# ScalarE issues the expert loop's next weights and layer 1's tail weights, in place of SyncE

## The edit

ScalarE gets a `before_expert` that issues the loop's weights for the next expert, after the same waits as before. In layer 1 it also issues the weights of tails 5, 6 and 7 and of the first loop expert, between the relus of tail steps 2 and 3. SyncE keeps the row loads and the paddings, and in layer 0 the tail weights and the first expert's weights.

```diff
 # SyncE
                 def load_first_expert():
                     sp.wait_ge(order_ready, m + 1)
-                    if m == 0:
-                        sp.wait_ge(L.tile_done, 2)
-                    else:
-                        w1_used(3)
-                        w2_used(3)
-                        w1_used(4)
-                        w2_used(4)
+                    sp.wait_ge(L.tile_done, 2)
...
                 else:
-                    next_w1(5, 0)
-                    next_w2(5, 0)
                     load_tails(3)
-                    next_w1(6, 1)
-                    next_w2(6, 1)
-                    next_w1(7, 2)
-                    next_w2(7, 2)
                     load_tails(4)
-                    load_first_expert()
...
                 def before_expert(pair, par, pairs):
-                    e = sp.value_load(plan[m][0:1, EXPERT, bass.ds(2 * pair + par, 1)], min_val=0, max_val=E - 1)
-
-                    def do():
-                        hold(sp, L.w1_split, 2 * pair + (par + 1))
-                        hold(sp, L.w2_split, 2 * pair + (par + 1))
-                        at = nc.s_assert_le(2 * pair + (par + 1), E - 1)
-                        after = sp.value_load(plan[m][0:1, EXPERT, bass.ds(at, 1)], min_val=0, max_val=E - 1)
-                        load_weights(sp, m, after, 1 - par)
-
-                    unless_last(sp, pair, par, pairs, do)
-                    return e
+                    return sp.value_load(plan[m][0:1, EXPERT, bass.ds(2 * pair + par, 1)], min_val=0, max_val=E - 1)
 # ScalarE, in the tails, after the relu of step n, quarter i
+                        if m == 1 and (n, i) in ((2, 0), (2, 2)):
+                            if i == 0:
+                                act.wait_ge(L.tail_half_done, 1)
+                            else:
+                                act.wait_ge(L.tile_done, 2)
+                            load_tail_w1(act, m, 5 + i // 2)
+                            load_tail_w2(act, m, 5 + i // 2)
+                        if m == 1 and (n, i) == (3, 0):
+                            act.wait_ge(L.tile_done, 3)
+                            act.wait_ge(order_ready, m + 1)
+                            load_weights(act, m, act.value_load(plan[m][0:1, EXPERT, 0:1], min_val=0, max_val=E - 1), 0)
+                        if m == 1 and (n, i) == (3, 2):
+                            load_tail_w1(act, m, 7)
+                            load_tail_w2(act, m, 7)
 # ScalarE, in the loop
+                def before_expert(pair, par, pairs):
+                    def do():
+                        hold(act, L.w1_split, 2 * pair + (par + 1))
+                        hold(act, L.w2_split, 2 * pair + (par + 1))
+                        at = nc.s_assert_le(2 * pair + (par + 1), E - 1)
+                        e = act.value_load(plan[m][0:1, EXPERT, bass.ds(at, 1)], min_val=0, max_val=E - 1)
+                        load_weights(act, m, e, 1 - par)
+
+                    unless_last(act, pair, par, pairs, do)
...
-                each_tile(act, m, lambda *a: None, body, tile, big, (None, behind))
+                each_tile(act, m, before_expert, body, tile, big, (None, behind))
```

## The computation

```python
def _moe2_ref(x, w_gate, w_output_gate, w1, w2):      # x: 10112 x 256
    logits = x @ w_gate
    e_idx = np.argmax(logits, axis=1)
    ...
    for e in range(E):
        mask = e_idx == e
        h = np.maximum(x[mask] @ w1[e], 0.0)
        ye = h @ w2[e]
        out[mask] = gate_w[mask, None] * eom[mask, e, None] * ye
```

## The kernel as it stood

| | |
|---|---|
| time, median of 3 runs | 1380.35 us (1380.13 to 1381.87) |
| profiled execution, its own time | 1381.11 us |
| its span | 1379.3 us |
| mean granted TensorE clock, share of full speed | 0.964 |
| TensorE matmul busy | 1268.0 us (92%) |
| VectorE busy | 726.6 us (53%) |
| ScalarE busy | 491.8 us (36%) |
| GpSimd busy | 327.5 us (24%) |
| HBM, read and written over the span | 101 GB/s |

### Its profile

How to read it: one execution, slowest core, us unless ns; L and a number is a source line. 1 busy time by engine, 2 the same in 40 slices (tenths; PEclk the granted TensorE clock), 3 DMA queues, 4 the chain that set the end, 5 groups by cost and what they waited for, 6 DMA issues and landing times.

```text
span 1379.3 us, 28427 instructions
## 1 busy us (share of the span) xinstructions
PE 1268.0 (92%) x10126; PEld 1239.0 (90%) x10127; DVE 726.6 (53%) x2528; ACT 491.8 (36%) x1171; POOL 327.5 (24%) x461
## 2 busy tenths in 40 slices
PE   7997844979999999999999984899999999999996
PEld 6887744969999999999999984799999999999996
DVE  5677871245655655655555652144444455444454
ACT  5556851223232333433233321222323343332343
POOL 1005773112122121212212122122222222222222
PEclk9998986989999999999999996999999999999998
DMA  8755556761111111111111136611111131111130
GB/s 305 286 204 200 195 197 228 273 235 40 39 39 46 32 47 39 40 39 39 43 35 47 35 119 242 223 33 43 46 46 46 46 103 42 46 46 43 43 107 28
DMA packets 75222, 137.57 MB, mean 100 GB/s; under 512 B 8836, under 2 KB 54799, under 8 KB 74160
## 3 DMA queue, kind: packets, MB, share of 16 engines
q1 hardware_dynamic: 54336, 92.68, 20.4%
q0 software_dynamic: 12288, 31.74, 6.2%
q10 hardware_dynamic: 8560, 12.68, 2.6%
HBM read 101.02 MB, written 38.57 MB: 101 GB/s over the span
## 4 chain that ended last, share of the span: by engine, by line
PE 77%; DMA 3%; SPq 1%; issue 1%; POOL 1%; DVE 1%; ACTq 0%; POOLq 0%; ACT 0%; DVEq 0%
PE ps L1515 32%; PE ps L1500 32%; PE ps L1409 3%; PE ps L1455 3%; PE ps L1423 2%; DMA x_in<-dispatched 2%; PE ps L1446 2%; PE ps L1416 1%; POOL dispatched L627 1%; DMA x_in_even<-dispatched 1%; DMA dispatched<-y_out,y_pos_i 0%; DMA dispatched<-pad_rows 0%; SPq L493 0%; SPq L414 0%; SPq L492 0%
## 5 line engine op out<-in xcount | busy, mean ns | idle before, releaser
L869 ACT ACTIVATE h_hi<-ps 128x256 fp32r<-128x256 f32 x624 | 240.0, 385 | 635.3 <-PE ps L1500 624.2
L1515 PE MATMUL ps<-w_hi,h_hi 128*128 128x256 f32 x1248 | 362.5, 290 | 0.0
L1267 DVE SCALAR_TENSOR_TENSOR h_lo<-ps,h_hi 128x256 fp32r<-128x256 f32 x624 | 264.0, 424 | 186.4 <-ACT h_hi L869 175.4
L1500 PE MATMUL ps<-xT_hi,w_hi 128*128 128x256 f32 x1248 | 358.5, 287 | 1.4 <-DVE w_lo L998 1.2
L1515 PE MATMUL ps<-w_hi,h_lo 128*128 128x256 f32 x1248 | 352.7, 283 | 0.0
L1515 PE MATMUL ps<-w_lo,h_hi 128*128 128x256 f32 x1248 | 352.7, 283 | 0.0
L1500 PE MATMUL ps<-xT_hi,w_lo 128*128 128x256 f32 x1248 | 351.3, 281 | 0.0
L1500 PE MATMUL ps<-xT_lo,w_hi 128*128 128x256 f32 x1248 | 351.0, 281 | 0.0
L1515 PEld LDWEIGHTS ps<-w_lo,h_hi 128*128 128x128 f32 x1248 | 238.8, 191 | 0.0
L1515 PEld LDWEIGHTS ps<-w_hi,h_lo 128*128 128x128 f32 x1248 | 238.6, 191 | 0.0
L1515 PEld LDWEIGHTS ps<-w_hi,h_hi 128*128 128x128 f32 x1248 | 238.4, 191 | 0.0
(11 more groups left out here) (220 smaller groups left out, 1674.7 us busy)
## 6 DMA issues: line engine op xcount, KB each, us to landing
x_in<-dispatched SPq DMA_DIRECT2D x80, 264.0 KB, 2.7
raw<-in_moe_w_dram SPq DMA_DIRECT2D x16, 1024.0 KB, 7.5
arena<-in_moe_w_dram SPq DMA_DIRECT2D x12, 1024.0 KB, 11.3
arena<-in_q_dram SPq DMA_DIRECT2D x13, 640.0 KB, 4.9
arena<-in_k_dram SPq DMA_DIRECT2D x13, 640.0 KB, 6.1
v_sb<-in_moe_w_dram SPq DMA_DIRECT2D x6, 1024.0 KB, 5.1
v_sb<-in_v_dram SPq DMA_DIRECT2D x4, 1280.0 KB, 7.5
v_sb<-in_v_dram SPq DMA_DIRECT2D x4, 1152.0 KB
```

The costliest lines, as they stand in the source:

```text
L869: nc.scalar.activation(h_hi[:, c, :], h_ps(c, SUB * P), ACT.Relu).then_inc(h_hi_ready[c], 1)
L1267: V.scalar_tensor_tensor(h_lo[:, c, :], h_ps(c, SUB * P), 0.0, h_hi[:, c, :], op0=ALU.max, op1=ALU.subtract).then_inc(h_ready[c], 1)
L1500: last = T.matmul(h_ps(c, SUB * P), w1_halves[w][:, par, d, c * P:(c + 1) * P], x_halves[x][:, d, :], start=(d == 0 and at == 0), stop=(d ...
L1515: last = T.matmul(y_ps[:, s * C:(s + 1) * C], h_halves[h][:, c, s * P:(s + 1) * P], w2_halves[w][:, par, c, :], start=(c == 0 and at == 0) ...
```

## Measured

Run time went down by 1.2%.

The kernel after takes 1365.0 us (median of 4, 1364.36 to 1366.29), beside 1381.11 us for the kernel before in the same runs: a ratio of 0.9882, 95% interval 0.9865 to 0.9899, or 16 us (1.2%) less. The profiled execution has a span of 1363.1 us, and its granted clock is 0.971 of full speed, against 0.964 before.

A forecast was written before the change was run, and what follows sets the result against it. TensorE was taken to set the pace in the expert loop, with gaps at the end of each layer's tails; 17.9 us saved less 3 for issuing gave about 15 us, or 1365.3 us, range 1360 to 1373 us.

The forecast's parts named there:

- The rows are issued some 4 us earlier in layer 0 and 9 us earlier in layer 1: End of each layer's tails: first loop tile's rows issued once their buffer is free, 4 and 9 us earlier.
- Both waits vanish, worth 8.2 and 5.3 us: End of each layer's tails: TensorE's waits for first loop tile's rows disappear, 8.2 us in layer 0, 5.3 in layer 1.
- The slow matmuls behind them vanish too, 2.2 us in each layer: Matmuls after the row waits, slowed by a lower clock, return to full pace, saving 2.2 us per layer.
- The sum of 17.9 us: Both layers' tail ends: row waits plus slow matmuls, 8.2 + 2.2 and 5.3 + 2.2, about 17.9 us saved.
- Issuing in front of the first relus of layer 0 costs about 2 us: Layer 0's loop start: two more transfers issued on ScalarE before its already late first relu add about 2 us.
- Issues between the relus of layer 1's tails, 1 us: Layer 1's tails: eight weight issues on ScalarE between relus may cost 1 us.
- The twelve later expert changes cost nothing: Later expert changes in the loop: ScalarE's issues counted as 0, since VectorE's splits and output scaling come no earlier.
- The other side: 14 issues that each hold the relus for 2 us, 28 us: Expert loop: 14 issues each delay relus and TensorE 2 us, 28 against 17.9, about 1390 us; slower given 0.05.
- the 3 us allowed for issuing: ScalarE's added issuing: about 2 us at layer 0's loop start and 1 us in layer 1's tails, subtracted from 17.9.

## Review

### Why the prediction was right

The main cause: at the start of each layer's loop the first tile's rows stood behind two megabytes of weights of the second expert on SyncE's queue, and TensorE waited for them, 8.16 us in layer 0 and 5.34 us in layer 1. The change takes the weights off that queue, both waits are gone in the trace after, and the kernel takes 1365.0 us instead of 1381.11. That the order of the issues is enough, without a second queue, is shown: with everything left on SyncE, and only the first tile's rows issued ahead of the next expert's weights, the kernel took 1364.31 us. In layer 0 these rows then landed 6.0 us after their issue, where they had taken 15.1 us behind the weights, and the stretch from the tails' first transposes to the loop's first matmul took 61.97 us, against 61.34 with the change and 73.07 before; in layer 1 it took 51.76 us, against 49.17 and 58.00.

The Trainium skill says of transfers issued by several engines ("Trainium Kernel Development and Optimization", section Key Constraints) that they run on the same 16 DMA engines, and that using several "only saves the sequencer's issue time". The run just told agrees in that SyncE alone did about as well. What a second queue gives by itself is not shown: in the kernel after, ScalarE issues the second expert's weights 20 us after the rows in layer 0 and 15 us after them in layer 1, when the rows have landed.

Point by point:

- *The rows are issued some 4 us earlier in layer 0 and 9 us earlier in layer 1.* Counted from each layer's first tails transposes it is 2.6 us and 9.0 us; in layer 0 most of the wait went because the rows landed sooner, not because they were issued sooner.
- *Both waits vanish, worth 8.2 and 5.3 us.* Right: no wait is left at either place where the first tile's rows are transposed.
- *The slow matmuls behind them vanish too, 2.2 us in each layer.* Right: 16 matmuls went from 5.94 to 3.62 us, and 32 from 9.43 to 7.07. The granted clock was 0.60 over 288.8 to 294.7 us before and 1.00 over the same work after; in the wait itself, over 283.8 to 286.5 us, it was 0.50, the lower of the two levels (1.2 GHz). The slow matmuls came again in layer 1 of a kernel that moves only layer 1's tail weights to ScalarE: there the wait was 3.75 us, and the 32 matmuls took 8.76 us.
- *The sum of 17.9 us.* Somewhat low: the two stretches from the tails to the loop lost 11.7 and 8.8 us, 20.6 in sum. About half of the rest can be named: 0.4 us of another wait for rows in layer 1, and transposes that take 0.60 instead of 1.12 us in each layer. The rest stays open.
- *Issuing in front of the first relus of layer 0 costs about 2 us.* The mechanism was right, the size was off: this term of the sum measured 4.8 us. The first loop tile took 18.75 us instead of 14.00, and with the issue put behind that tile's relus it took 14.96. The two issues, with the instructions around them, held the relu by about 3 us, TensorE waited 2.0 us for `h_lo`, the low part that VectorE makes after the relu, and then its granted clock fell to 0.51 over 293.2 to 296.7 us, which by an estimate from these two numbers cost another 1.7 us. The prediction had counted the first of these only. About 1 us is something else that it had not counted: without the old wait, TensorE arrives before VectorE has split the weights and scaled the last tail's output, and waits 1.2 us for that output (`y_sb`); VectorE was busy without a gap over 283.8 to 286.5 us.
- *Issues between the relus of layer 1's tails, 1 us.* Not seen as a wait of their own: in a kernel that moves only the loop's weights to ScalarE and leaves these issues on SyncE, the stretch from layer 1's tails to its loop was 2 us longer, not shorter.
- *The twelve later expert changes cost nothing.* Right as to the cost, wrong as to the count. With this input only two experts of layer 0 and four of layer 1 come into the loop, so ScalarE issues a next expert's weights four times: once at each loop's start, and at two later changes, at 1120.66 and 1322.79 us. From layer 1's loop to the end both kernels take 477.3 us, so the two later changes cost nothing; that twelve would cost nothing is not shown.
- *The other side: 14 issues that each hold the relus for 2 us, 28 us.* With four issues at that price it would have come to 8 us, so the 1390 us forecast for this side were out of reach. The relus were held once, in layer 0, where TensorE stood at the start of the loop with ScalarE still issuing.

The total fell where it was forecast, within 0.3 us, but that close it is partly luck: the stretches from the tails to the loop gave 2.7 us more than was counted, layer 0's first loop tile took 1.8 us more than all of the 3 us allowed for issuing, 2.1 us were lost at the border of the layers, and this trace began its tails 2.4 us earlier, which varies by as much between kernels that are the same up to there. Why the 2.1 us were lost is open. At the border SyncE waited 4.4 us for the paddings to land, where it had waited 2.8; the kernel with only the loop's weights moved has the same (4.4 us, and 533.8 us for this stretch), the other three do not (2.7 to 2.8 us, and 532.1 to 532.3), and nothing was run to find out what delays them.

### What to carry to other kernels

Rows issued 1.4 us behind two megabytes of weights on the same queue landed 15.1 us after their issue, and issued 1.6 us ahead of them 6.0 us after it. So a small transfer that an engine needs next should not be issued behind a large one that is needed much later; here swapping the two issues on one engine (1364.31 us) did about as much as moving the weights to another engine (1365.0 us). Where issues move to an engine that computes, look for the one place where that engine's next instruction is already waited for, and issue behind it: with the same issues after the first tile's relus, layer 0's first loop tile took 14.96 us instead of 18.75 (the kernel took 1360.95 us instead of 1365.0, with intervals that overlap). And when a wait is removed, what it hid shows, here about 1 us of VectorE's splits and scaling. Count in the trace how often a path is taken before giving it a price: the loop's issue was priced for 14 times here, and ran four times.

### What the runs showed of the hardware

An issue is not always short. Of the 26 issues of one megabyte of weights that ScalarE makes in the kernel after, 23 take 0.37 to 0.60 us, but the one at 288.14 us took 1.67 us, with five such transfers issued by ScalarE in the 8 us before; the trace has nothing else on ScalarE meanwhile.

Ahead of ScalarE's first relu of layer 0's loop the trace shows 11.00 us in which it was idle for "issue", of which the DMA issues themselves are a small part: from the end of the last weight issue of the tails at 285.12 us to the next issue at 287.66 us, 2.5 us pass that the profile does not itemize.
